# Seven block products for the first down projection, with its sums made on VectorE

### Which function is being tuned?

```python
attn = retention(q, k, v)                 # (4, 8, 768, 64), decayed running state
x = attn as (3072, 512)                   # tokens x features
h = (x @ w1) * (x @ w2) @ w3              # d_ff 1024
x2 = h @ w_out                            # first expert layer, 512 columns
h2 = max(x2 @ m1, x2 @ m2, x2 @ m3)       # d_ff 768
out = h2 @ m_out                          # (3072, 512), float32
```

### What does the change do?

The first down projection becomes a third Strassen stage (`down1`): per batch two quads, one per pair of output row tiles, of seven products each; a product is two granules of h times a weight block of wf, 4 tiles x 3 passes x 2 quads = 24 matmuls. The four sums of h that the scheme wants are made by VectorE in `sum_h`, in the set of h in SBUF, behind the joins of each second quad, and all seven blocks are stored to DRAM in one transfer. The four sums of wf are made by VectorE in the last batch of up1. The pieces of the second up projection's weights are now summed by GpSimd, five of nine of them split during the down projection and four in the first quads of up2. The store of wf moves from the third-last round of the retention to behind the stores of the second-last. Tiles and banks are placed anew.

```diff
+            def sum_h(pair):
+                x = h_set[pair % 2]
+                dve.wait_ge(up1.c11_joined, pair + 1)
+                dve.wait_ge(up1.joined, 3 * (pair + 1))
+                nc.vector.tensor_tensor(x[:, 4], x[:, 6], x[:, 2], ALU.subtract).then_inc(h_sums, 1)
+                dve.wait_ge(h_sums, 4 * pair + 1)
+                nc.vector.tensor_tensor(x[:, 2], x[:, 2], x[:, 0], ALU.subtract).then_inc(h_sums, 1)
+                dve.wait_ge(h_sums, 4 * pair + 2)
+                nc.vector.tensor_tensor(x[:, 1], x[:, 6], x[:, 2], ALU.subtract).then_inc(h_sums, 1)
+                dve.wait_ge(h_sums, 4 * pair + 3)
+                nc.vector.tensor_tensor(x[:, 5], x[:, 3], x[:, 1], ALU.subtract).then_inc(h_sums, 1)
...
                 make_c12(up1, q)
                 join_rest(up1, q)
+                if place % 2 == 1:
+                    sum_h(q // 2)
                 if b == 0 and 1 <= place < 6:
                     for step in range(STEP_FROM[place], STEP_FROM[place + 1]):
                         piece_step(6 + step // STEPS, step % STEPS)
...
                     low_item(up1, b + 1, 1)
                 if b < 3 and place == 7:
                     low_item(up1, b + 1, 6)
-                if b == 3 and 2 <= place < 6:
-                    low_wf(place - 2)
-                if b == 3 and 5 <= place < 7:
-                    low_h(place - 5)
+                if b == 3:
+                    for step in WF_STEPS.get(place, ()):
+                        wf_step(step)
+                if b == 3 and place == 6:
+                    low_h(0)
+                    low_h(1)
...
+            def x2_product(b, n, mp):
+                q = 2 * b + mp
...
+                if n == 3:
+                    pe.wait_ge(down1.s1_done, q + 1)
+                if n == 4:
+                    pe.wait_ge(down1.t_done, q + 1)
+                if n == 5:
+                    pe.wait_ge(down1.v_done, q + 1)
+                if n == 6:
+                    pe.wait_ge(down1.c22_done, q + 1)
+                for c in range(2):
+                    g = 2 * (PRODUCTS * b + n) + c
+                    if mp == 0:
+                        pe.wait_ge(hh_split, g + 1)
+                    for j in range(2):
+                        mm = three(bank_of(down1, q, n), wf_hi[:, n, 2 * c + j, mp], wf_lo[:, n, 2 * c + j, mp],
+                                   hh_hi[g % 6][:, j], hh_lo[g % 6][:, j], OPENS[n] and c == 0 and j == 0,
+                                   c == 1 and j == 1)
+                mm.then_inc(down1.product, 1)
...
-            for mt in range(2, KD):
-                x2_part(0, 0, mt)
-            for g in range(1, 32):
-                for mt in range(KD):
-                    x2_part(g // 4, g % 4, mt)
+            for w in range(28):
+                for mp in range(2):
+                    if w > 0:
+                        x2_product(w // PRODUCTS, w % PRODUCTS, mp)
...
-                if i == ROUNDS - 3:
-                    sp.wait_ge(wf_copied, K1)
-                    sp.dma_start(wf_dram[:, 0:7], wf_stage[:, :, :]).then_inc(wf_stored, 16)
-                    sp.dma_start(wf_dram[:, 7], wf_last[:, :]).then_inc(wf_stored, 16)
...
                 if i >= CHUNKS:
                     store_y(i)
+                if i == ROUNDS - 2:
+                    sp.wait_ge(wf_copied, K1)
+                    sp.dma_start(wf_dram[:, 0:7], wf_stage[:, :, :]).then_inc(wf_stored, 16)
+                    sp.dma_start(wf_dram[:, 7], wf_last[:, :]).then_inc(wf_stored, 16)
...
+            for p in range(8, 17):
+                made = 4 * (p - 8)
+                pool.wait_ge(piece_loaded[p], 16)
...
+                total, second, third = piece_sum[p]
+                nc.gpsimd.tensor_tensor(total[:, :], piece_raw[p][:, 1], piece_raw[p][:, 3], ALU.add)\
+                    .then_inc(m_sums, 1)
...
             for q in range(up2.total):
...
                 join_rest(up2, q)
+                for p, k in m_late_steps(q):
+                    piece_low(p, k)
```

More of the change, by code:

```diff
@@ L53, in products_done, with products_done_down @@
     return {step: i + 1 for i, step in enumerate(order)}
+def products_done_down():
+    return {(2 * b + mp, n): 2 * (PRODUCTS * b + n) + mp + 1
+            for b in range(BATCH) for n in range(PRODUCTS) for mp in range(2)}
 QUERIES = np.concatenate([np.arange(0, P, 2), np.arange(1, P, 2)])
@@ L92 @@
     results: list
+    places: dict
+    stores: int
     temps: list
@@ L198, in build @@
-        hh_at = [73728, 79872, 29184]
+        h_set = [tile(f"h_set{i}", R + a, [PRODUCTS, HALF]) for i, a in enumerate((52224, 91136))]
+        temp1 = tile("temp1", R + 101888, [3, HALF])
+        wf_raw = [tile(f"wf_raw{i}", R + a, [FF1]) for i, a in enumerate((78848, 82944, 87040, 0))]
+        wf_sum = [tile(f"wf_sum{i}", R + a, [FF1]) for i, a in enumerate((4096, 106496))]
+        wf_hi = tile("wf_hi", 0, [PRODUCTS, K1 // 2, 2, P], F32R)
+        wf_lo = tile("wf_lo", 57344, [PRODUCTS, K1 // 2, 2, P], F32R)
@@ L211, in build @@
[L211 to L219, removed]
@@ L220, in build @@
-        o_sb = [tile(f"o_sb{i}", R + 61440 + 2048 * i, [D]) for i in range(4)]
+        t2_bufs = [tile(f"t2_buf{i}", R + 105472 + 3072 * i, [2, HALF]) for i in range(2)]
+        h2_set = [tile(f"h2_set{i}", a, [4, HALF]) for i, a in enumerate((47104, 92160))]
+        temp2 = [tile(f"temp2_{i}", a, [2, HALF]) for i, a in enumerate((75776, 78848))]
+        v_temp2 = tile("v_temp2", 81920, [HALF])
+        mo_raw = tile("mo_raw", 98304, [K2, D])
+        mo_hi = tile("mo_hi", R, [K2, D], F32R)
@@ L222, in build @@
+        mo_lo = tile("mo_lo", R + 28672, [K2, D], F32R)
+        h2_raw = [tile(f"h2_raw{i}", a, [K2, HALF]) for i, a in enumerate((R + 43008, R + 91136))]
+        h2_hi = [tile(f"h2_hi{i}", a, [K2, HALF], F32R) for i, a in enumerate((R + 52224, 18432))]
+        h2_lo = [tile(f"h2_lo{i}", a, [K2, HALF], F32R) for i, a in enumerate((R + 61440, 27648))]
+        o_sb = [tile(f"o_sb{i}", 36864 + 2048 * i, [D]) for i in range(4)]
         bank = [ctx.enter_context(nc.psum_tensor(f"bank{i}", [P, 512], F32)) for i in range(8)]
@@ L322, in build, with wf_item, m_steps, m_late_steps @@
         X_STORES = (3, 3, 2, 2, 2)
[L324 to L329, removed]
+        def wf_item(n):
+            return (wf_raw[0], wf_sum[1], wf_sum[0], wf_raw[2], wf_raw[1], wf_raw[3], wf_sum[0])[n][:, :]
+        def m_steps(w):
+            first = M_STEPS * (w - M_FROM)
+            return [(8 + k // PRODUCTS, k % PRODUCTS) for k in range(max(first, 0), first + M_STEPS)
+                    if k < M_EARLY * PRODUCTS]
+        def m_late_steps(q):
+            first = M_EARLY * PRODUCTS + M_LATE_STEPS * q
+            return [(8 + k // PRODUCTS, k % PRODUCTS) for k in range(first, first + M_LATE_STEPS)
+                    if k < 9 * PRODUCTS]
         def result(u, q, half, t):
-            return u.results[u.group(q) % 2][:, t, half]
+            return u.results[u.group(q) % 2][:, u.places[half, t]]
         def s1_buf(u, q):
@@ L473, in _ @@
             for pair in range(4):
-                store_results(up1, pair, h_dram)
+                store_h(pair)
             load_x(2)
             for pair in range(4, 8):
-                store_results(up1, pair, h_dram)
+                store_h(pair)
             load_x(3)
             for pair in range(8, 12):
[L480 to L485, removed]
+                store_h(pair)
@@ L496, in load_h @@
                     .then_inc(h_loaded[g % 4], 16)
             sp.wait_ge(up1.items_ready, PRODUCTS * 4)
[L499 to L504, removed]
+            for i in (1, 3, 0, 2):
+                tiles, cols = slice(4 * (i // 2), 4 * (i // 2) + 4), slice(256 * (i % 2), 256 * (i % 2) + 256)
+                sp.dma_start(wf_raw[i][:, :].rearrange("p (k c) -> p k c", k=4), wf_dram[:, tiles, cols])\
+                    .then_inc(wf_loaded[i], 16)
@@ L505, in _ @@
+            sp.wait_ge(up1.product, up1.done[8 * 3 - 1, 6])
             for g in range(4):
                 load_h(g)
-            store_results(up1, 14, h_dram)
-            store_results(up1, 15, h_dram)
+            for pair in range(12, 15):
+                store_h(pair)
+            for g in range(4, 8):
+                load_h(g)
+            store_h(15)
             def load_m(p):
-                if p >= 10:
+                if p < 10:
+                    sp.wait_ge(up1.product, up1.done[up1.total - 1, 6])
+                    sp.wait_ge(up1.joined, 3 * 16)
+                elif p < 13:
@@ L524, in _ @@
[L524 to L527, removed]
+            for w in range(28):
+                b, n = w // PRODUCTS, w % PRODUCTS
+                if n == 0 and b > 0:
+                    store_x2(2 * b - 1)
+                if w + 4 < 28:
+                    load_h(2 * (w + 4))
+                    load_h(2 * (w + 4) + 1)
+                if w == 1:
                     load_m(8)
                     load_m(9)
```

(228 more changed lines are left out.)

245 lines of the change are left out of this document (104 added, 141 removed).

### What did one profiled run look like?

One profiled execution on the slowest core, in us unless ns is written; L12 is line 12 of the kernel. 1 busy time (PEld: TensorE's weight loads), 2 busy tenths in 40 slices (PEclk: granted clock), 3 DMA queues, 4 the chain that ended last, 5 costly groups with the idle time before them and its releaser, 6 DMA issues.

```text
span 858.5 us, 13885 instructions
## 1 busy us (share of the span) xinstructions
PE 843.1 (98%) x5656; PEld 810.4 (94%) x5656; DVE 517.0 (60%) x929; ACT 259.8 (30%) x512; POOL 36.2 (4%) x34
## 2 busy tenths in 40 slices
PE   7999979999999999999999999999999999999998
PEld 5889969999999999999999999999999999988886
DVE  4869756884675666636664545775775676652220
ACT  4556452230121312135653410210220121223331
POOL 0035430000000000000000000000000000000000
PEclk9999999999999999999999999999999999999999
DMA  9649982113131134176656221131121131444531
GB/s 365 283 169 358 355 314 98 37 66 119 73 111 60 52 119 163 38 235 212 203 178 187 89 111 38 37 111 38 37 111 38 37 111 38 147 131 171 171 127 63
DMA packets 47646, 115.97 MB, mean 135 GB/s; under 512 B 3808, under 2 KB 28384, under 8 KB 45536
## 3 DMA queue, kind: packets, MB, share of 16 engines
q1 hardware_dynamic: 47584, 115.10, 38.0%
HBM read 75.24 MB, written 39.85 MB: 134 GB/s over the span
## 4 chain that ended last, share of the span: by engine, by line
PE 93%; DMA 2%; DVE 2%; SPq 1%; issue 1%; ACT 0%; DVEq 0%
PE bank L597 29%; PE bank L599 29%; PE bank L598 29%; PE bank L667 2%; PE bank L631 2%; DMA v_sb<-qkv 1%; DVE xs_lo L1057 1%; PE bank L652 1%; PE bank L685 1%; DMA k_sb<-qkv 1%; SPq L392 1%; DVE h_set L1168 0%; SPq L432 0%; DVE temp L1168 0%; DMA fold_raw<-fold 0%
## 5 line engine op out<-in xcount | busy, mean ns | idle before, releaser
L597 PE MATMUL bank<-xs_hi,m_hi 128*128 128x384 f32 x504 | 168.6, 335 | 0.9 <-DVE h_set L1168 0.9
L599 PE MATMUL bank<-xs_hi,m_lo 128*128 128x384 f32 x504 | 168.4, 334 | 0.0
L598 PE MATMUL bank<-xs_lo,m_hi 128*128 128x384 f32 x504 | 168.4, 334 | 0.0
L597 PE MATMUL bank<-xs_hi,w_hi 128*128 128x384 f32 x448 | 149.9, 335 | 0.0
L599 PE MATMUL bank<-xs_hi,w_lo 128*128 128x384 f32 x448 | 149.6, 334 | 0.0
L598 PE MATMUL bank<-xs_lo,w_hi 128*128 128x384 f32 x448 | 149.6, 334 | 0.0
L1168 DVE TENSOR_TENSOR temp<-temp,bank 128x384 f32<-128x384 f32 x152 | 83.5, 553 | 70.5 <-PE bank L599 70.4
L1168 DVE TENSOR_TENSOR h_set<-h_set,bank 128x384 f32<-128x384 f32 x140 | 77.5, 553 | 64.1 <-PE bank L599 63.2
L597 PEld LDWEIGHTS bank<-xs_hi,m_hi 128*128 128x128 f32 x504 | 94.6, 188 | 1.9 <-DVE xs_lo L1057 1.7
L598 PEld LDWEIGHTS bank<-xs_lo,m_hi 128*128 128x128 f32 x504 | 94.6, 188 | 0.0
L599 PEld LDWEIGHTS bank<-xs_hi,m_lo 128*128 128x128 f32 x504 | 94.6, 188 | 0.0
(11 more groups left out here) (84 smaller groups left out, 1190.5 us busy)
## 6 DMA issues: line engine op xcount, KB each, us to landing
h_scratch<-h_set SPq DMA_DIRECT2D x56, 384.0 KB, 3.0
h_raw<-h_scratch SPq DMA_DIRECT2D x32, 384.0 KB, 3.7
h_raw<-h_scratch SPq DMA_DIRECT2D x8, 1152.0 KB, 6.3
k_sb<-qkv SPq DMA_DIRECT2D x12, 512.0 KB, 6.2
q_sb<-qkv SPq DMA_DIRECT2D x12, 512.0 KB, 7.0
v_sb<-qkv SPq DMA_DIRECT2D x12, 512.0 KB, 6.1
x_scratch<-x_out SPq DMA_DIRECT2D x8, 768.0 KB, 5.3
x_raw<-x_scratch SPq DMA_DIRECT2D x4, 1536.0 KB, 7.6
```

The lines of the kernel that those rows point to most:

```text
L597: nc.tensor.matmul(dst, w_hi, v_hi, start=first, stop=False, skip_group_check=True)
L598: nc.tensor.matmul(dst, w_hi, v_lo, start=False, stop=False, skip_group_check=True)
L599: return nc.tensor.matmul(dst, w_lo, v_hi, start=False, stop=last, skip_group_check=True)
```

### What were the times without the change?

| what | before |
|---|---|
| median of 3 runs | 859.25 us (857.99 to 861.55) |
| profiled execution | 860.28 us, span 858.5 us |
| TensorE matmul busy | 843.1 us (98%) |
| VectorE busy | 517.0 us (60%) |
| ScalarE busy | 259.8 us (30%) |
| GpSimd busy | 36.2 us (4%) |

### What did the forecast say?

TensorE was taken to bound the kernel where the change acts. The terms summed as 859.3 - 16.5 - 1.5 + 6 + 1 + 1.5 = 849.8 us, taken as 849 us, range 843 to 855.

### What happened to the run time?

New time over old: 1.0134, so slower.

The kernel became 1.3% slower: 871.35 us (870.14 to 871.66, 4 runs) against 860.25 us (857.99 to 861.55, 4 runs) for the kernel before, ratio 1.0134 with a 95% interval of 1.0111 to 1.0157.

The account below looks back on a forecast made before the run.

Parts of the forecast that it names:

- The matmuls saved, 16.5 us: First down projection: 96 of 3 x 256 matmuls go, at 0.172 us each, 16.5 us, all of it on the path.
- The stalls of the sums, 2 us at each of three batch ends and spare time elsewhere: First up projection: four sums, about 2.3 us, delay the next v only at batch ends, 6 us in all.
- The same stalls, term by term: First up projection: 6 us at batch ends, 1 us in the first batch, 1.5 us at its end behind the last sums.
- The strongest way to the other side: VectorE behind in every pair of quads, late pieces in the second up projection: some 22 us of stalls, 865 us; slower 0.04.
- Room on VectorE and ScalarE in the new stage: New first down projection stage: VectorE and ScalarE have room for their work; no time was put down for it.
- The store of wf behind the last loads, 1.5 us gained: Store of the folded weight moves behind the last loads: part of the 2.5 us wait for v_sb goes, 1.5 us.

### Why was the prediction wrong?

849 us were forecast, 843 to 855, and 871.35 us were measured. The main cause of the slowdown is the four sums of h in their place on VectorE. Put alone into the kernel before, behind the joins of each second quad, four such operations made it 16.2 us slower (876.1 against 859.9 us, ratio 1.0194), and the first up projection took 247.6 in place of 231.1 us. In the changed kernel that stage took 250.2 us; with the sums left out for 14 of the 16 pairs it took 234.8 us and the kernel 852.6 us. The 19.1 us that the stage lost outweigh the 16.5 us of matmuls saved. The second cause lies in the down projection itself, which gave 5.2 us where 16.5 were there to be had: with all but four of the 56 loads of h left out it took 121.1 in place of 130.0 us. With both cut it took 120.0 us and the kernel 845.3 us.

- **The matmuls saved, 16.5 us: right in size.** 96 matmuls fewer at 0.172 us. With the sums and loads cut, the stage took 120.0 us against 135.2 us before, so 15.2 us of it could be seen.
- **The stalls of the sums, 2 us at each of three batch ends and spare time elsewhere: the step that failed.** The mechanism was right, and so, nearly, was its size at a batch end: TensorE waited 1.5 us at each of the three, and the sums put 2.4 us ahead of the next v, for 2.3 estimated. What was wrong is that a pair of quads "has spare time for them, save at the end of a batch". VectorE does idle in each pair, but little of it lies between the second quad's last product and the next v: 1.6 us in a pair of the kernel before with nothing more to do there (idle ahead of the v at 205.54 us), 0.7 us in one with a difference (220.10 us), none at a batch end. Between that last product and the one that wants the next v, TensorE does five products of six matmuls, which at 0.172 us each take 5.2 us. The last block (c12), two joins, four sums and v take 4.4 us of that (207.58 to 211.43 us in the changed kernel, and 0.55 us for v). Pairs with nothing more there did not stall (no wait from 200 to 216 us); those with a difference stalled 0.2 us; those with weight pieces, items or parts of wf behind the sums 0.5 to 1.6 us.
- **The same stalls, term by term.** By places, TensorE waited 4.5 us at the batch ends, for 6 put down; 3.7 us in the first batch, for 1 (1.6 of them for the low part of a weight piece); 5.2 us in the pairs of the other batches, for nothing; and 0.9 us for a low part of h behind the last sums, for 1.5. Another 1.6 us, in the first quad, are not of the sums. The stage lost 19.1 us where 8.5 had been put down for it and its end. The waits in its profile, 15.0 us, come short of that; part of the rest is that a wait is counted from a matmul's modelled end, 334 ns after its start, while the next could have started after 172: 14 x 0.16 = 2.3 us.
- **The strongest way to the other side was named, and came in part.** 865 us, with VectorE behind in every pair and some 22 us of stalls, had been named (859.3 - 16.5 - 1.5 + 22 would be 863.3), and a slower kernel given a chance of 0.04. TensorE did wait for v behind 12 of the 16 pairs, 11.8 us in all; late pieces in the second up projection, which were to add to it, cost nothing to speak of: from there to the end the kernel took 0.7 us more. The spare time of a whole pair had been held against it, and not the time between one product and one v.
- **Room on VectorE and ScalarE in the new stage: true, and beside the point.** With the loads left out and all the work of both left in, the stage took 121.1 us. What failed here is a term left at nothing without a reason, the loads: a granule of h now serves two tiles and no longer four, so 56 loads replace 32 while the stage gets shorter. ScalarE waited 19.8 us for such loads, 15 times; without them the stage was 8.9 us shorter. Whether that is the wait for a buffer and a landing or the traffic itself was not shown. With GpSimd's sums, a rival for this, cut short, the stage took 1.3 us less in one run.
- **The store of wf behind the last loads, 1.5 us gained: right in sign.** The first up projection began 3.2 us earlier, and the 2.5 us wait for v_sb was gone. How much of this is the store is not shown: over the six profiles of the changed kernel and its variants that start lies between 120.4 and 124.9 us, against 127.1 and 128.6 us in the two in which the store kept its old place. The change also makes the first v of that projection wait for the stores of x, which its description does not name; TensorE waited 1.6 us there.

Were it the amount of VectorE's work and not its place, moving the sums would have changed nothing. With the same sums made behind the next quad's v, where VectorE had idled, the up projection fell from 250.2 to 238.2 us, and the kernel took 863.3 us. Of these 12.0 us, 1.3 lie in the first quad, ahead of any sum; so about 10.7 of the 19.1 us are the place. Another 7.1 us stayed when the sums stood there, with new waits for another result of VectorE (the tile temp, 3.8 us), and what of them is amount was not separated.

### What carries over to other kernels?

An engine's idle time in a stage says little about what can be added; look up between which two events the added work stands, and add up what already stands there against the time that the bottleneck takes from the one to the other. When a change cuts the matmuls that use a loaded tile, count the loads per microsecond again, as a term of the sum. And an operation can be had much cheaper by moving it to where its engine waits for the bottleneck anyway: some 11 us of one stage here, with no work taken away.

### What did the runs show of the hardware?

In a chain of four VectorE operations, each waiting on a semaphore for the one before, one starts every 0.59 us (256.52, 257.11, 257.70 in the changed kernel), where independent ones of the same size start every 0.47 us (254.80, 255.27). The Trainium skill, in "VectorE: DVE Perf Modes", section "The DRAIN you can't avoid", says of eight copies with a semaphore after each that the semaphore costs nothing extra; for these subtractions, each waiting for the one before, it costs 0.12 us each time, and the measurement decides.

VectorE's low part of a 128x256 block of a piece took 634 ns in the mean of the 15 made from raw blocks, and 469 ns in that of the 20 made from sums, in the stage in which GpSimd made its sums; in a run with these sums cut to 2 of 256 columns it took 421 ns, the mean of all 35. The Trainium skill, in "GPSIMD Engine Reference", section "8. Key points", says that the two share SBUF interfaces and contend where VectorE has two SBUF inputs; the trace agrees.

TensorE's clock fell to its lower level, 1.2 GHz, soon after a wait of 2.15 us in the down projection. TensorE's timeline of the changed kernel: after 2.15 us of idle time the matmuls start 0.17 to 0.25 us apart at first, and from 402.43 us on 0.31 to 0.32 us apart.

```profile
401.65 0.41 PE L676 MATMUL bank<-hh_hi,wf_hi 128*128 128x384 f32 x1 [2.15 <-issue]
...
402.43 0.52 PE L677 MATMUL bank<-hh_lo,wf_hi 128*128 128x384 f32 x1
402.74 0.53 PE L678 MATMUL bank<-hh_hi,wf_lo 128*128 128x384 f32 x1
```

Over the stretch of 398 to 404 us the granted clock was 0.87, over 404 to 410 us 0.85, and from 410 us on 1.00 again. Ten matmuls ran at the wide spacing, so the lower level cost about 1.5 us (10 x 0.15 us, an estimate from these rows). That the wait brought it on is not shown: after another wait as long, 2.1 us for x_set up to 464.7 us, the granted clock stayed at 1.00 (464 to 470 us).
